# Block 3's scores and maximum placed among the first products instead of in the prolog

## The edit

Loads (SyncE): q and k of block 3 are issued after the values of the first block instead of after its scores. The weights of chunk 3 no longer wait for the third block's scores; they follow those q and k. Scores (TensorE): block 3's leave the place between the turning of blocks 0 and 1, and stand after the first products of chunks 0 and 1, ahead of chunk 2's. Maximum and subtraction (VectorE): they stand behind the split of chunk 0's gate. No matmul, load or VectorE operation is added or dropped.

```diff
             sp.dma_start(second.v, v_blocks[1]).then_inc(v_in_1, 16)
-            sp.wait_ge(s_done, 1)
-            load_q_k(SUB, home, q_k_in)
             load_weights(1)
             sp.dma_start(third.v, v_blocks[2]).then_inc(v_in_2, 16)
             load_weights(2)
-            sp.wait_ge(s_done, SUB)
+            sp.wait_ge(o_done, 1)
+            load_q_k(SUB, home, q_k_in)
             load_weights(3)
             sp.wait_ge(o_done, 2)
             sp.dma_start(home.v, v_blocks[SUB]).then_inc(v_in, 16)
...
             turn_probs(0, home)
-            pe.wait_ge(q_k_in, 64)
-            scores(fourth)
             turn_probs(1, second)
...
             product_by_passes(0)
             product_by_passes(1)
+            pe.wait_ge(q_k_in, 64)
+            scores(fourth)
             for s in range(2, LEAD):
                 first_product(0, s, x_at(0), check_w=True, free=(s >= 2))
...
                     if first and s == 1:
+                        softmax_max(SUB, fourth)
+                        softmax_less_max(SUB, fourth)
                         rest_of_first_weights(2, 1)
                         rest_of_first_weights(W_AHEAD - 1, 0)
...
             rest_of_first_weights(2, 0)
-            softmax_max(SUB, fourth)
-            softmax_less_max(SUB, fourth)
             rest_of_first_weights(0, 1)
             rest_of_first_weights(1, 1)
             tile(0, first=True)
```

## The program it belongs to

```python
# attention within chunks of 64 positions, 4 x 8 heads x 576 positions, head dim 64, float32
scores = scale * (q_c @ k_c.transpose)
scores = scores - max(scores, axis=-1)
attn = exp(scores); attn = attn / (sum(attn, axis=-1) + 1e-9)
x = (attn @ v_c)                      # -> [2304 tokens, 512]
# first feed-forward, d_ff 2048
h = x @ w_in
g = h * tanh(log1p(exp(h)))
x = g @ w_out
# second feed-forward
h = x @ w2_in
g = where(h >= 1, h, where(h <= -1, 0, (h + 1) ** 2 / 4))
out = g @ w2_out
```

## Baseline

| | us |
|---|---|
| median of 3 runs | 796.73 (796.69 to 798.1) |
| the profiled execution's own time | 796.77 |
| its span | 794.9 |
| TensorE busy | 787.9 (99%) |
| VectorE busy | 563.0 (71%) |
| ScalarE busy | 324.0 (41%) |

### One profiled run, no edit

How to read it: one execution, slowest core, us unless ns; L and a number is a source line. 1 busy time by engine, 2 the same in 40 slices (tenths; PEclk the granted TensorE clock), 3 DMA queues, 4 the chain that set the end, 5 groups by cost and what they waited for, 6 DMA issues and landing times.

```text
span 794.9 us, 14226 instructions
## 1 busy us (share of the span) xinstructions
PE 787.9 (99%) x5866; PEld 769.4 (97%) x5866; DVE 563.0 (71%) x970; ACT 324.0 (41%) x437; POOL 0.7 (0%) x6
## 2 busy tenths in 40 slices
PE   7999999999999999999999999999999999999998
PEld 7999999999999999999999999999999999999998
DVE  6988567546755664664545678768787899899994
ACT  6754122313313231331334446546677543333331
POOL 0000000000000000000000000000000000000000
PEclk9999999999999999999999999999999999999999
DMA  8553244233525333344132252342876547444421
GB/s 295 185 166 113 82 144 139 88 113 135 175 87 169 112 116 113 113 170 173 50 139 93 98 181 104 135 168 110 292 257 205 149 136 216 139 133 133 134 80 54
DMA packets 74657, 113.13 MB, mean 142 GB/s; under 512 B 6240, under 2 KB 47712, under 8 KB 74592
## 3 DMA queue, kind: packets, MB, share of 16 engines
q1 hardware_dynamic: 74160, 111.44, 41.7%
q10 hardware_dynamic: 432, 0.79, 0.3%
HBM read 69.21 MB, written 42.99 MB: 141 GB/s over the span
## 4 chain that ended last, share of the span: by engine, by line
PE 98%; DVE 1%; DMA 0%; ACT 0%; issue 0%
PE ps L666 9%; PE ps L667 8%; PE ps L668 8%; PE ps L649 8%; PE ps L648 8%; PE ps L647 8%; PE ps L702 7%; PE ps L705 7%; PE ps L704 7%; PE ps L813 7%; PE ps L796 4%; PE ps L797 4%; PE ps L795 4%; PE ps L814 3%; PE ps L595 1%; PE ps L563 1%
## 5 line engine op out<-in xcount | busy, mean ns | idle before, releaser
L1001 ACT ACTIVATE raw<-ps 128x384 f32<-128x384 f32 x96 | 47.2, 492 | 256.4 <-PE ps L649 256.3
L666 PE MATMUL ps<-xg_hi,w_all 128*128 128x384 f32 x384 | 130.3, 339 | 0.0
L667 PE MATMUL ps<-xg_lo,w_all 128*128 128x384 f32 x384 | 128.5, 335 | 0.0
L668 PE MATMUL ps<-xg_hi,w_all 128*128 128x384 f32 x384 | 128.4, 334 | 0.0
L649 PE MATMUL ps<-xg_hi,w_all 128*128 128x384 f32 x376 | 125.8, 335 | 0.0
L647 PE MATMUL ps<-xg_hi,w_all 128*128 128x384 f32 x376 | 125.7, 334 | 0.0
L648 PE MATMUL ps<-xg_lo,w_all 128*128 128x384 f32 x376 | 125.7, 334 | 0.0
L1284 DVE CAST xg_hi<-raw 128x384 fp32r<-128x384 f32 x96 | 34.3, 357 | 76.7 <-PE ps L668 76.5
L702 PE MATMUL ps<-xg_hi,w_all 128*128 128x384 f32 x240 | 80.5, 336 | 0.0
L704 PE MATMUL ps<-xg_lo,w_all 128*128 128x384 f32 x240 | 80.3, 335 | 0.0
L705 PE MATMUL ps<-xg_hi,w_all 128*128 128x384 f32 x240 | 80.3, 335 | 0.0
(11 more groups left out here) (132 smaller groups left out, 1582.9 us busy)
## 6 DMA issues: line engine op xcount, KB each, us to landing
g_scratch<-raw SPq DMA_DIRECT2D x48, 384.0 KB, 2.5
raw<-g_scratch SPq DMA_DIRECT2D x144, 128.0 KB, 2.5
sums<-raw SPq DMA_DIRECT2D x16, 896.0 KB, 4.9
raw<-sums SPq DMA_DIRECT2D x16, 896.0 KB, 5.1
raw<-w_in SPq DMA_DIRECT2D x24, 256.0 KB, 3.5
raw<-w_out SPq DMA_DIRECT2D x24, 256.0 KB, 4.5
raw<-q_blocks SPq DMA_DIRECT2D x18, 256.0 KB, 4.9
raw<-v_blocks SPq DMA_DIRECT2D x18, 256.0 KB, 2.8
```

The lines of the kernel that those rows point to most:

```text
L666: pe.matmul(bank, wh, gh, start=(s == 0), stop=False)
L667: pe.matmul(bank, wh, gl, start=False, stop=False)
L668: mm = pe.matmul(bank, wl, gh, start=False, stop=(s == CHUNKS - 1))
```

## Expected

TensorE, busy 99% of the span, was taken to bound the kernel. 796.73 us + 0.5 for the scores + 0.15 for the stall gave 797.4 us, +0.08%, 8 times in 10 within 796.3 to 798.6.

## On the chip

The kernel needs nearly the same time, 0.32% more.

| | before | after |
|---|---|---|
| median, us | 796.91 (8 runs, 796.69 to 798.15) | 799.87 (8 runs, 798.21 to 800.51) |
| the profiled execution's own time | 796.77 | 800.34 |
| its span | 794.9 | 798.5 |
| TensorE busy | 787.9 | 791.6 |
| ScalarE busy | 324.0 | 324.6 |

The ratio is 1.0032, 95% interval [1.0023, 1.0041]: slower by about 2.5 us [1.8, 3.3], where no measurable change was predicted.

The account below looks back on a forecast made before the run.

Parts of the forecast that it names:

- the strongest way to slower: Late loads of block 3's q, k and chunk 3's weights: products slip about 2 us, to 799.5 us; slower by over 0.2%: 0.11.
- No gain in the prolog: TensorE's prolog: removing block 3's scores, 0.64 us, only lengthens idle time; block 1's turning still starts at 12.10 us.
- Scores in the full stream: TensorE, between the products: block 3's 32 score matmuls add 0.47 us, the first term, +0.5 us.
- A stall of 0.1 to 0.2 us before chunk 2's second product: VectorE's later maximum and subtraction delay chunk 2's split, so TensorE waits: the second term, +0.15 us.
- later steps have more room: TensorE's steps after chunk 2's second product have more room against VectorE's delay; no further loss was added.

Follow-up runs that it names:

- the filler: The changed kernel with four idle matmuls where block 3's scores stood, between the turning of blocks 0 and 1: 800.01 us, ratio to before 1.0035.

## Looking back

### Why the prediction was wrong

**The main cause.** The change slows the kernel because q and k of block 3 and the weights of chunk 3, 1 MB in four transfers, are issued only when the first values are done. They stand ahead of the weights of chunks 4 and 5 in SyncE's queue. The output weights of chunk 5 are issued at 20.51 instead of 18.05 us and land at 26.90; ScalarE waits 0.91 and 1.54 us for chunks 4 and 5, its third gate (the nonlinearity of chunk 2) starts at 31.23 instead of 27.79 us, and TensorE stands still twice: 0.76 us until that gate was made, and 0.74 us for a split of VectorE, which had waited 0.89 us for ScalarE's next rounding. With such late loads alone put into the kernel before (q and k loaded a second time, scores and VectorE's order as they were), it took 799.32 us against 797.21, ratio 1.0024; with the old load order put back into the changed kernel it took 798.28 us, ratio 1.0013, against 1.0032 for the whole change. A part of the differences between the first two profiles is a longer prolog: with the old load order put back the issue came at 18.92 us and the gate at 28.80.

**The loads: the step that failed.** That q, k and the weights of chunk 3 move behind 15 us, that the queues run empty, and that the catching up costs 2.6 us at 390 GB/s with products about 2 us late and 799.5 us in the end, was written down as the strongest way to slower. It was left out of the sum, at nothing, and a slowdown by over 0.2% got a chance of 0.11. It is what happened: the late loads alone cost 1.9 us [1.2, 2.6]. The transfers had not been followed one by one. The trace of before gave a hint: SyncE issued a load every 0.47 us, so four more ahead are 1.9 us, and the output weights took 2.9 to 5.6 us, median 4.6, from issue to landing. Issued at 18.05 + 1.9 us, chunk 5's would by the median have landed at about 24.6 us, an estimate, while ScalarE rounded them at about 23.5. In the changed kernel they were issued 2.46 us later, 1.17 us of it in one long issue of k, and landed 6.39 us after their issue.

The Trainium skill, "Perfetto Trace Analysis", section "What 'DMA-bound' means", lists the issuing engine's sequencer as one of the places where transfers can be bound, seen as a solid track of DMA slices. The trace agrees: from 15.64 to 20.94 us SyncE's rows stand 0.04 us apart, while the DMA share was 0.48 from 16 to 18 us and 0.63 from 18 to 20. That chunk 5's output weights landed only at 26.90 us is likely the volume too: from 20 to 28 us the DMA share was 0.99 or more in every stretch of 2 us.

**No gain in the prolog: true at one of TensorE's rates only.** It was said that block 3's scores lie in time in which TensorE waits for VectorE's normalisation of block 1, so that taking them out brings nothing forward. In the profile before that holds: the turning of block 1 (the transposition of its probabilities) waited 0.15 us for the normalisation. But TensorE ran there at the higher of two rates; the eight idle matmul records just ahead of the turning took 1.16 us. In the kernel with the late loads alone, whose scores stand at the same place, they took 2.07 us, and the scores outlast the normalisation:

```profile
12.10 0.69 DVE L1248 TENSOR_TENSOR raw<-raw 128x512 f32<-128x512 f32 x1
```

```profile
12.79 1.11 PE L567 MATMUL ps<-raw 64*64 64x64 f32 x30
13.69 2.13 PE L584 MATMUL ps<-raw 64*64 64x64 f32 x64
```

The normalisation was done at 12.79 us, the turning started at 13.69. The changed kernel, with idle records of 2.07 us too, has no such break:

```profile
10.66 4.28 PE L579 MATMUL ps<-raw 64*64 64x64 f32 x96
```

From the start of the idle records to the first product it took 9.03 us with the scores in the prolog, and 8.57 us in the changed kernel and 8.62 us with the old load order put back. So at the lower rate the change brings the first product about 0.4 us forward, as far as three profiles of one execution each show. How often an execution takes which rate is not known.

**Scores in the full stream, +0.5 us: mechanism right, too small.** The start of the next product moved by 0.62 us, and the step behind it grew by 0.12 us: 0.74 us. The 0.47 us was one row of the chain, taken as the whole cost of a group that also interrupts the stream.

**A stall of 0.1 to 0.2 us before chunk 2's second product, from VectorE's new order: only a part.** With the old load order put back it is 0.3 us. The prediction held that later steps have more room. They have not: some 0.4 us more is lost between block 4's and block 5's scores (18.56 us from the one to the other, before 18.19). That loss does not belong to VectorE's order alone, as with only the late loads added it took 18.59 us.

**The parts add up.** 1.0 us for the moved scores and VectorE's order and 1.9 us for the loads are 2.9 us; the whole change measured 2.5 us [1.8, 3.3]. Both parts hold the 0.4 us between block 4's and block 5's scores, which the whole change loses only once (18.60 us there). How the 1.0 us divides was not run. The trace with the old load order put back gives the scores 0.74 us, chunk 2's second product 0.4 us with the longer step behind it, and the later place 0.4 us, less the 0.4 us of the prolog: 1.1 us, an estimate.

### What to carry to other kernels

When a change moves loads, follow each load that stands behind them in the same queue to its reader: its issue, the bytes ahead of it and its landing, before giving the late arrival a small chance. A queue that ran empty early was no spare capacity here: the DMA share fell to 0.05 from 14 to 16 us, and what was not carried then came back when the next weights were due. If data must be loaded late, keep the loads that can be early in front of it: with the weights of chunk 3 alone ahead of the late q and k, ScalarE's wait was gone and the kernel took 798.57 us instead of 799.87. And read a wait from more than one execution before calling a place free: here the prolog's free place was there at one of TensorE's rates and not at the other.

### What the runs showed of the hardware

Most issues of a 256 KB load on SyncE's queue took 0.43 us and the next began 0.04 us later; at the 390 GB/s that the DMA engines moved when busy, the transfer is 0.66 us, an estimate. The Trainium skill, "DMA: Bandwidth & Descriptors", section "Issuing engines are not separate DMA queues", calls the sequencer's time to initiate a DMA usually small beside the DMA itself; here it was two thirds of it, and the measurement decides. One issue, of k, took 1.60 us in the changed kernel, 0.44 us in the kernel before with the late loads added, 1.07 us with the weights of chunk 3 early and 1.43 us with the filler; why was not tried.

TensorE's rate in the prolog differs between executions with the same instructions. The eight idle records ahead of the turning took 1.16 us in the profile of before and 2.07 us in that of the changed kernel, while the granted clock read 1.00 in both. With the late loads alone, whose TensorE order is that of before, they also took 2.07 us:

```profile
7.76 1.16 PE L899 MATMUL ps<-raw 128*128 128x128 f32 x8
```

```profile
8.54 2.07 PE L898 MATMUL ps<-raw 128*128 128x128 f32 x8
```

```profile
8.95 2.07 PE L903 MATMUL ps<-raw 128*128 128x128 f32 x8
```

Those three rows are of the kernel before, of the changed kernel and of the late loads alone. So the prologs of two profiles are not to be compared without a look at these records: the very first product started at 16.43 us before, and between 17.11 and 18.16 us in the five others. The Trainium skill, "TensorE: Matmul & The Clock Gate", section "Seeing it yourself", warns that the recorded clock events have been seen to be unreliable; the durations above, with 1.00 beside them, agree with that warning.
